# x stays transposed from attention to mixer: halves joined by a copy in SBUF, inverse sums as rows, one program without a barrier

### Which function is being tuned?

```python
q_pool = q.reshape(B, H, S // 2, 2, D).mean(axis=3)
scores = q_pool @ k.transpose(0, 1, 3, 2) / np.sqrt(D)
attn = np.exp(scores - scores.max(-1, keepdims=True))
attn = attn / (attn.sum(-1, keepdims=True) + 1e-9)
x = (attn @ v).transpose(0, 2, 1, 3).reshape(B, 576, 512)

h = np.maximum(x @ w_in, 0.0)                    # [512, 1024]
u, v = h[..., :512], h[..., 512:]
v_n = (v - mean(v)) / np.sqrt(var(v) + 1e-6)
v_s = einsum('ts,bsd->btd', w_spatial, v_n) + b_spatial[None, :, None]
x = (u * v_s) @ w_out
# then 8 experts: each token goes to its argmax expert, or to that of the
# token before it where its local gate is >= 0.5
out[b, s] = p[e] * (np.maximum(x[b, s] @ w1[e], 0) @ w2[e])
```

### What was edited?

`out_t` is no longer turned back. A DMA copies its partitions 64 to 127 (the low half) to a buffer `moved` on partitions 0 to 63, VectorE adds the two in place, for each head of the pair by itself, and the sum is stored by channels. The nine columns of sums get 1e-9 added, are inverted on VectorE, turned once per pair on TensorE and stored as rows. q is loaded in an order of rows in which queries stay in sequence. The mixer loads x by channels into two slots, loads the inverse rows to all partitions of a head, multiplies on GpSimd, and has no turns of x; the splits read SBUF. There is one block for all three stages: the `late` parts of the mixer (loads, normalisation and splits of the first two tiles of batch 0, and the low parts of w_in) run inside attention's last pair, and waits on semaphores of attention stand where the barrier was.

```diff
-                elif n == 8:
-                    move_sums(1, j)
-                if n >= NT - KD and not after:
+            if n < 3 and not after:
...
+                for k in ((0,), (1,), (2, 3))[n]:
                     high(win_h[:, k], stage[:, k * DF:(k + 1) * DF], s["win_hi"])
+            if n > SHARED and not after:
+                late(n)
...
-            def fold(g):
-                for i, n in enumerate(FOLDS[g]):
-                    mm = nc.tensor.transpose(misc[:, i * P:(i + 1) * P], out_t[:, n * P:(n + 1) * P], ident)
-                    mm.then_inc(s["fold_done"], 1)
+        def turn_inverse(j):
+            pe.wait_ge(s["inverse_ready"], j + 1)
+            nc.tensor.transpose(misc[0:NT, 0:P], inverse[:], ident).then_inc(s["inverse_turned"], 1)
...
+        def move(j, side):
+            first, last = ((0, T), (T, 2 * T))[side]
+            sp.wait_ge(s["acc_evac"], 4 * j + 2 * side + 3)
+            sp.dma_start(moved[:, first:last], out_t[DH:P, first:last]
+                         ).then_inc(s["b_moved" if side else "a_moved"], 16)
+        def store_a(j):
+            sp.wait_ge(s["a_added"], j + 1)
+            sp.dma_start(x_dram[j, 0], out_t[0:DH, 0:T]).then_inc(s["a_stored"], 16)
...
+        def acc_out(g, pair):
+            if g in (0, 2):
+                stored, count = (("a_stored", 16), ("b_stored", 32))[g // 2]
+                act.wait_ge(s[stored], count * pair + 1)
...
-            def fold_evac(g, pair):
-                nc.vector.tensor_reduce(
-                    x_pair[:, t:t + 2, 1 + par * DH:1 + (par + 1) * DH],
-                    misc[:, i * P:(i + 2) * P].rearrange("p (t h d) -> p t d h", t=2, h=2), AX.X, ALU.add
-                ).then_inc(s["fold_evac"], 1)
+        def invert_sums(j):
+            nc.vector.reciprocal(inverse[:], sums[:]).then_inc(s["inverse_ready"], 1)
+        def add_moved(j, side):
+            first, last = ((0, T), (T, 2 * T))[side]
+            dve.wait_ge(s["b_moved" if side else "a_moved"], 16 * (j + 1 + side))
+            nc.vector.tensor_tensor(out_t[0:DH, first:last], out_t[0:DH, first:last], moved[:, first:last],
+                                    ALU.add).then_inc(s["b_added" if side else "a_added"], 1)
...
+            if n == 0 and before:
+                invert_sums(j - 1)
+                add_moved(j - 1, 0)
+            elif n == 4:
+                add_moved(j - 1, 1)
...
-        for k in range(KD):
-            mm = nc.tensor.transpose(x_bank(t)[:, k * P:(k + 1) * P], x_in[:, t, k, 1:P + 1], ident)
-            mm.then_inc(s["x_turned"], 1)
...
+        def load_x(b, t):
+            rows = rows_of(t)
+            if t >= 2 or not (isinstance(b, int) and b == 0):
+                sp.wait_ge(s["x_lo"], QT * b + max(t - 1, 0))
+            sp.dma_start(x_part(t, 0), xd[b, :, :, t * P:t * P + rows]).then_inc(x_loaded[t], 16)
+            for par in range(2):
+                first = (t + par * QT) * P if t < QT - 1 else t * P + par * REM
+                sp.dma_start(x_part(t, 1)[par * DH:(par + 1) * DH],
+                             inv_d[b, :, first:first + rows].unsqueeze(0).to_broadcast([DH, KD, rows])
+                             ).then_inc(x_loaded[t], 16)
+        def normalise(b, t):
+            pool.wait_ge(x_loaded[t], 48 * (b + 1))
+            nc.gpsimd.tensor_tensor(x_part(t, 0), x_part(t, 0), x_part(t, 1), ALU.mult).then_inc(s["x_normed"], 1)
...
+        def late(n):
+            k = n - QT
+            cols = slice(FH, DF)
+            nc.gpsimd.tensor_tensor(win_l[:, k, cols], win_raw[:, k, cols], win_h[:, k, cols].bitcast(F32),
+                                    ALU.subtract).then_inc(s["win_lo_v"], 1)
+            if n in (QT + 1, QT + 2):
+                normalise(0, n - QT - 1)
...
         def v_tile(b, t):
             if t == 0 and isinstance(b, int) and b == 0:
-                pe.wait_ge(s["win_lo"], 1)
+                pe.wait_ge(s["win_lo_v"], KD)
+                pe.wait_ge(att["neg_done"], 9 * PAIRS)
```

More of the change, by code:

```diff
@@ L143, in attention @@
     out_t = sb("out_t", [P, NT * P])
+    moved = sb("moved", [DH, NT * P])
     neg_max = sb("neg_max", [P, 3])
     row_sum = sb("row_sum", [P, NT])
-    x_pair = sb("x_pair", [P, QT - 1, XW])
-    x_rest = sb("x_rest", [P, DH + 2])
+    sums = sb("sums", [P, NT])
+    inverse = sb("inverse", [P, NT])
+    inverse_t = sb("inverse_t", [NT, P])
     pad_row = sb("pad_row", [P, ROW])
@@ L214, in extra @@
             return None
[L215 to L220, removed]
-            return None
-        pair = j - 1 if n < AHEAD else j
-        return job + (None, pair, "fold_evac", 4 * pair + job[1] + 1)
+        if n >= AHEAD and not after:
+            return None
+        pair = j + 1 if n >= AHEAD else j
+        return job + (pair, "prep_evac", prep_number(pair, *job[1:]) + 1)
     def extra_before(j, n, slot, before, after):
@@ L737, in mixer_and_routing, with sync_program, load_kq, load_v @@
-def mixer_and_routing(nc, ctx, x_dram, consts, stage, shared, w_spatial, b_spatial, w_out,
+    def sync_program(sp, late):
+        def load_kq(par, head):
+            sp.dma_start(k_nat[par][:], k_d[head]).then_inc(k_loaded[par], 16)
+            src = q_d[head]
+            sp.dma_start(
+                q_nat[par][:, par:par + SHARED],
+                src[0:2 * MAIN].rearrange("(t p r) d -> p t r d", t=SHARED, r=2),
+            ).then_inc(q_loaded[par], 16)
+            if par == 1:
+                for i in range(2):
+                    sp.dma_start(
+                        q_nat[1][i * REM:(i + 1) * REM, 0],
+                        q_d[head - 1 + i][2 * MAIN:].rearrange("(p r) d -> p r d", r=2)
+                    ).then_inc(q_loaded[1], 16)
+        def load_v(par, head):
+            sp.dma_start(v_nat[par][:], v_d[head]).then_inc(v_loaded[par], 16)
+        def move(j, side):
[6 more added lines that the diff above has]
+            sp.dma_start(x_dram[j, 0], out_t[0:DH, 0:T]).then_inc(s["a_stored"], 16)
+        def store_b(j):
+            sp.wait_ge(s["b_added"], j + 2)
+            sp.dma_start(x_dram[j, 1, :, MAIN:T], out_t[0:DH, T:T + REM]).then_inc(s["b_stored"], 16)
+            sp.dma_start(x_dram[j, 1, :, 0:MAIN], out_t[0:DH, T + REM:2 * T]).then_inc(s["b_stored"], 16)
+        def store_inverse(j):
+            sp.wait_ge(s["inverse_evac"], j + 1)
+            sp.dma_start(inv_dram[j], inverse_t[:]).then_inc(s["inverse_stored"], 16)
+        for par in range(2):
+            load_kq(par, par)
+            if par == 0:
+                sp.dma_start(consts[:], shape_consts).then_inc(consts_loaded, 16)
+        for par in range(2):
+            load_v(par, par)
+        sp.dma_start(stage[:].rearrange("p (k n) -> p k n", k=KD), w_in.rearrange("(k p) n -> p k n", p=P)
+                     ).then_inc(s["win_loaded"], 16)
+        for stored in ("a_stored", "b_stored", "inverse_stored"):
+            sp.sem_inc(s[stored], 1)
+        for par in range(2):
+            sp.wait_ge(s["split_done"], par + 1)
+            load_kq(par, 2 + par)
+        sp.wait_ge(s["v_split"], 1)
+        load_v(0, 2)
+        def pair(j, before, two_after, after):
+            if before:
+                store_a(j - 1)
+            if two_after:
+                sp.wait_ge(s["split_done"], 2 * j + 3)
+                load_kq(0, 2 * j + 4)
+            if before:
+                move(j - 1, 1)
+                store_inverse(j - 1)
+            if after:
+                sp.wait_ge(s["v_split"], 2 * j + 2)
+                load_v(1, 2 * j + 3)
+            if before:
+                store_b(j - 1)
+            if two_after:
+                sp.wait_ge(s["split_done"], 2 * j + 4)
+                load_kq(1, 2 * j + 5)
+            if not after:
+                late(0)
+            move(j, 0)
+            if two_after:
+                sp.wait_ge(s["v_split"], 2 * j + 3)
+                load_v(0, 2 * j + 4)
+        pair(0, False, True, True)
+        with sp.Fori(1, PAIRS - 2) as j:
+            pair(j, True, True, True)
+        pair(PAIRS - 2, True, False, True)
+        pair(PAIRS - 1, True, False, False)
+        move(PAIRS - 1, 1)
+        late(1)
+        store_a(PAIRS - 1)
+        store_inverse(PAIRS - 1)
+        store_b(PAIRS - 1)
+        late(2)
@@ new lines, in tensor_program, with prep, turn_q, do_extra @@
+    def tensor_program(pe):
+        def prep(par, m, bank=misc):
+            for i in range(3):
+                mm = nc.tensor.transpose(bank[:, i * P:(i + 1) * P], k_parts[par][:, 3 * m + i].bitcast(F32),
+                                         ident)
+            mm.then_inc(s["prep_done"], 1)
+        def turn_q(out, i):
+            return nc.tensor.transpose(out, q_sums[:, i].rearrange("p s d -> p (s d)"), ident)
+        def turn_inverse(j):
+            pe.wait_ge(s["inverse_ready"], j + 1)
+            nc.tensor.transpose(misc[0:NT, 0:P], inverse[:], ident).then_inc(s["inverse_turned"], 1)
+        def do_extra(j, n, slot, before, after):
```

(268 more changed lines are left out.)

737 lines of the change are left out of this document (216 added, 521 removed).

### What does the profiler show before the change?

One profiled execution on the slowest core, in us unless ns is written; L12 is line 12 of the kernel. 1 busy time (PEld: TensorE's weight loads), 2 busy tenths in 40 slices (PEclk: granted clock), 3 DMA queues, 4 the chain that ended last, 5 costly groups with the idle time before them and its releaser, 6 DMA issues.

```text
span 1160.3 us, 23393 instructions
## 1 busy us (share of the span) xinstructions
PE 1083.1 (93%) x7145; PEld 993.7 (86%) x7146; DVE 714.6 (62%) x1269; ACT 595.7 (51%) x1168; POOL 574.2 (49%) x733
## 2 busy tenths in 40 slices
PE   6999999999999999999599999999939999899997
PEld 5999999999999999999489998989827787687875
DVE  3888888888888888888444272735626532733422
ACT  4777787777777777777152323324304322623211
POOL 5888888888988888887321030210213301411210
PEclk9999999999999999999799999999959999999999
DMA  6445543345554334433330104020237412530110
GB/s 200 143 154 162 151 129 123 109 146 152 162 162 140 119 105 132 152 121 102 90 97 1 42 19 136 0 78 2 77 139 271 156 36 67 210 125 28 36 46 23
DMA packets 68160, 126.06 MB, mean 109 GB/s; under 512 B 8286, under 2 KB 19678, under 8 KB 68128
## 3 DMA queue, kind: packets, MB, share of 16 engines
q1 hardware_dynamic: 38768, 53.13, 14.9%
q10 hardware_dynamic: 23376, 52.59, 14.4%
q0 software_dynamic: 5984, 19.95, 4.8%
HBM read 69.29 MB, written 57.40 MB: 109 GB/s over the span
## 4 chain that ended last, share of the span: by engine, by line
PE 40%; DVE 4%; DMA 2%; issue 2%; DVEq 1%; ACT 1%; POOL 1%; SPq 0%; POOLq 0%; ACTq 0%
PE second_ps L1715 10%; PE wide L958 8%; PE first_ps L1707 8%; PE tall L958 5%; PE tall L1027 3%; PE smalls L1027 3%; PE ht_ps L1699 1%; PE xt_ps L1692 1%; DVEq L1581 1%; DMA x_and_u<-moe_w 1%; DMA w_raw<-moe_w 1%; PE smalls L1098 1%; PE smalls L949 0%; DMA x_and_u<-x_heads 0%; DVE val L1420 0%
## 5 line engine op out<-in xcount | busy, mean ns | idle before, releaser
L674 DVE TENSOR_SCALAR_CACHE_REDUCE probs<-scores 128x1152 f32<-128x1152 f32 x144 | 195.3, 1356 | 80.0 <-PE scores L496 80.0
L496 PE MATMUL scores<-k_t,q_t 128*128 128x384 f32 x960 | 197.4, 343 | 3.6 <-DVE q_t L679 1.9
L503 PE MATMUL ring<-consts,probs 128*128 128x128 f32 x1296 | 181.1, 273 | 1.2 <-DVE pt_l L726 1.2
L605 ACT ACTIVATE probs<-probs,neg_max 128x1152 f32<-128x1152 f32 x144 | 180.8, 1256 | 0.4 <-DVE probs L674 0.3
L643 ACT CAST pt_h<-ring 128x384 fp32r<-128x384 f32 x288 | 138.7, 482 | 79.3 <-PE ring L503 76.0
L521 PE MATMUL acc<-pt_h,v_parts 128*128 128x256 f32 (+1 forms) x576 | 171.1, 319 | 4.6 <-POOL pt_l L347 4.1
L496 PEld LDWEIGHTS scores<-k_t,q_t 128*128 128x128 f32 x960 | 163.5, 190 | 5.2 <-issue 2.3
L521 PE MATMUL acc<-pt_l,v_parts 128*128 128x256 f32 (+1 forms) x576 | 157.5, 295 | 0.0
L503 PEld LDWEIGHTS ring<-consts,probs 128*128 128x128 f32 x1296 | 150.6, 141 | 6.9 <-issue 3.2
L347 POOL TENSOR_TENSOR pt_l<-mid,pt_h 128x384 fp32r<-128x384 f32 x144 | 145.7, 1012 | 12.0
L726 DVE TENSOR_TENSOR pt_l<-ring,pt_h 128x384 fp32r<-128x384 f32 x288 | 145.6, 547 | 0.0
(11 more groups left out here) (241 smaller groups left out, 2444.2 us busy)
## 6 DMA issues: line engine op xcount, KB each, us to landing
sorted_tokens<-pad_row ACTq DMA_DIRECT2D x16, 2570.0 KB, 11.4
x_and_u<-moe_w POOLq DMA_DIRECT2D x10, 1024.0 KB, 7.3
k_nat<-k SPq DMA_DIRECT2D x32, 288.0 KB, 2.8
v_nat<-v SPq DMA_DIRECT2D x32, 288.0 KB, 4.5
q_nat<-q SPq DMA_DIRECT2D x32, 256.0 KB, 3.0
w_raw<-moe_w ACTq DMA_DIRECT2D x3, 2048.0 KB, 9.4
rows_in<-sorted_tokens SPq DMA_DIRECT2D x23, 257.0 KB, 2.7
x_heads<-x_pair SPq DMA_DIRECT2D x16, 260.0 KB, 2.3
```

The costliest lines, as they stand in the source:

```text
L496: mm = nc.tensor.matmul(scores[:, c, 0:CK], q_t[:, side, n + par], k_t[par][:, c * CK:(c + 1) * CK], start=(i == 0), stop=(i == len(terms) ...
L503: mm = nc.tensor.transpose(ring[c][:, i * P:(i + 1) * P], probs[n % 3][:, c, i * P:(i + 1) * P], ident)
L605: nc.scalar.activation(probs[n % 3][:], probs[n % 3][:], ACT.Exp, bias=neg_max[:, n % 3:n % 3 + 1], scale=-1.0, accum_out=row_sum[:, n:n + ...
L674: nc.vector.tensor_scalar(probs[n % 3][:], scores[:, :, 0:CK], -0.5 * DH ** -0.5, None, ALU.mult, ALU.min, accum_out=neg_max[:, n % 3:n % ...
```

### How long did it take before?

| | |
|---|---|
| median of 3 runs | 1164.11 us (1160.85 to 1164.44) |
| the profiled execution's own time | 1161.99 us |
| span of its profile | 1160.3 us |
| TensorE matmul busy | 1083.1 us, 93% |
| VectorE busy | 714.6 us, 62% |
| ScalarE busy | 595.7 us, 51% |
| GpSimd busy | 574.2 us, 49% |
| chain that ended last, by engine | TensorE 40%, VectorE 4%, DMA 2% |
| GpSimd's subtraction, 128x384 into `pt_l` | 144 times, mean 1012 ns |

### Faster or slower?

The edit hardly moved the run time (-0.35%).

| | before | after |
|---|---|---|
| median | 1163.47 us (9 runs) | 1159.63 us (9 runs, 1155.37 to 1160.84) |
| ratio | | 0.9965, 95% interval 0.9953 to 0.9977 |
| profiled execution, own time | 1161.99 us | 1160.34 us |
| its span | 1160.3 us | 1158.7 us |

What follows compares the result with a forecast made beforehand. The prediction took TensorE to set the pace where the change acts. Gains of 14 + 15 + 8 = 37 us from 1164.1 gave 1127; 1 us for uncovered waits made it 1128 us, range 1119 to 1141.

Steps and rivals of the forecast that it cites:

- 14 us from fewer turns in attention: Attention on TensorE: 144 turns back go, 16 turns of inverse sums come; 128 fewer at 0.11 us give 14 us.
- 15 from the border between attention and mixer: Between attention and mixer: 14 us from an earlier first value tile, 2 from the clock, 1 taken back; net 15.
- 8 from the mixer without turns of x: Mixer: 20 groups of turns dropped at 0.44 us, 9 us, of which 8 counted as two lay in the standstill.
- less 1 for new waits: Whole kernel: 1 us added to the time for waits that shorter TensorE work uncovers.
- a trade against the four reductions that fell away: VectorE in attention: four reductions a pair traded for two additions of 64x576 and small pieces; no new wait expected.
- The way to a slower kernel: Attention: late moves, stores, additions hold VectorE and ScalarE 3 us a pair; 48 us lost, about 1175 us; slower: 0.03.
- the first value tile starts 14 us sooner: Border: first value tile starts at 558, when the last weighing is through, instead of 572.09, saving 14 us.
- the other tiles lose 1 us: Border: tiles 2 to 4 of x are loaded late through two slots; 1 us taken back.
- The clock: Border on TensorE: no standstill keeps the clock up; first twelve matmuls take 2.8 instead of 4.98 us, gaining 2 us.

### Why the prediction missed: the additions held the ring, and the border had other queues

The forecast was 1128 us, from 1164: 14 us from fewer turns in attention, 15 from the border between attention and mixer, 8 from the mixer without turns of x, less 1 for new waits. Measured were 1159.63 us against 1163.47, ratio 0.9965.

**Main cause: the two additions per pair on VectorE.** The prediction held them to be a trade against the four reductions that fell away, with no new wait. That step failed. They stand between the reduction of the scores and the copy that empties a PSUM bank of the ring of transposed probabilities, and TensorE waits for that bank: 12.3 us of such waits in 400 us of attention, none in the kernel before. A pair went from 33.6 us to 33.9 or 34.4 instead of down to 32.6. With the additions left out, and the rest of the change in place, the kernel took 1132.36 us, a ratio of 0.9745 to the kernel before, and a pair was 1.0 us shorter than before, so the turns themselves were priced well (0.9 us a pair). With the same additions moved behind the last subtraction of tiles 1 and 5, where VectorE would have waited for scores, it took 1136.6 us (0.9776), with pairs of 32.75 us. So about 23 of the missing 32 us (1159.63 less 1136.6, from two sets of runs) hang on the place of two instructions. TensorE had nothing to spare: in the kernel before it was busy 99% of the time from 100 to 500 us.

**Why they are long.** The reductions that they replaced read PSUM and took 0.42 us. The additions read two SBUF operands of 64x576; alone they take 0.75 us; where a GpSimd instruction on SBUF had begun first they took 1.20 or 2.03. Cut to 64x1 they still took 0.60 or 1.43 us, as long as what was left of GpSimd's instruction, and the kernel took 1142.16 us: 9.8 us more than without them, most of it waiting, as such a column took 0.15 us with no GpSimd instruction running. The Trainium skill, "SBUF — State Buffer", under Terms, says that VectorE and GpSimd arbitrate for a shared port pair that is held for the full instruction, "the loser **fully blocks**". The trace agrees: 1.43 us for one column beside GpSimd's 1.42, and GpSimd's next subtraction at 1.92 instead of 1.42 us behind a full addition. But contention is not the whole cause: in the shifted place the additions took 1.47 and 2.15 us, longer still, and cost almost nothing.

**The way to a slower kernel, as it was put, did not happen.** It was that moves, stores and additions come late because their DMAs queue, and hold VectorE and ScalarE by 3 us a pair. The moves landed in 2.3 us in the median; in the pairs no addition waited for one, and ScalarE waited for no store. The additions were suspected for their data, but their price came from where they stand in VectorE's order.

**The border: 15 us forecast, 3.7 measured in the profiles.** Two steps failed: that the first value tile starts 14 us sooner, with the last weighing, and that the other tiles lose 1 us. Counted from the start of the last pair, the first value matmul came at 45.7 us instead of 56.4, a gain of 10.7; from there to the gates it took 24.4 us instead of 17.3, a loss of 7.0, of which 6.8 are the two waits told below.

From the start of the last pair to the end of its weighing it took 45.9 us instead of 39.9: three of the four subtractions for w_in and two normalisations stand ahead of GpSimd's last low part of the probabilities, and the last weighing waited 2.94 us for that low part. The value tiles then had a wait of 3.81 us for tile 2, whose loads stood behind the last move in SyncE's order, and the gates one of 2.99 us, since TensorE there waited for two memsets and a copy that VectorE does behind the last tile's statistics. These are the waits of TensorE from 520 to 600 us in the kernel after (us in total, times, longest; 4.2 is the sum of three waits, the 2.94 us among them):

```profile
PE acc L519 <- POOL pt_l L361: 4.2, 3, 2.9
...
PE tall L1001 <- DVE x_parts L1339: 3.8, 1, 3.8
...
PE wide L1001 <- DVE tokens L1494: 3.0, 1, 3.0
```

Two of these causes were taken away by themselves. With the w_in subtractions moved from GpSimd to VectorE, the loads put ahead of the last move in SyncE's order, and with the additions in their first place, the kernel took 1159.23 us (0.9976, interval 0.9958 to 0.9993). The last weighing then ended 41.7 us after the last pair's start, but the low part of tile 2 waited in VectorE's order, behind the last addition and seven memsets, so TensorE stood still for 4.15 us ahead of tile 2. With these two, VectorE's order and the early wait at the gates all changed, on top of the shifted additions, the kernel took 1128.24 us, 8.4 us less than with the shift alone; the border was 4.9 us shorter in the profiles, and where the rest came from is not shown. That it reached the forecast number doesn't make the forecast sound: it took three orders and a wait that the change did not have.

The clock was also counted wrongly. It was to stay up as TensorE no longer stands still, and to bring 2 us. But TensorE was busy for only 2.06 of the 5 us from 565 to 570, and the granted clock read 0.65 there and 0.66 from 570 to 575; it read 0.52 from 580 to 585, behind the wait for tile 2 (1.2 GHz is 0.50, 2.4 GHz is 1.00). The sixty value matmuls took 24.4 less 6.8 us of waits, about 17.6 us, where those of the next batch, at 1.00, took 13.64.

**The mixer: the sum came out, its parts did not.** 8 us were forecast from the turns of x, at 0.44 us for each group of four. From the first gate matmul to the end of the span it took 563.0 us instead of 570.9, 7.9 us less. But only 15 of the 20 groups of turns lay in that stretch, 6.6 us at that price, so part of the agreement is luck. The five value tiles of a batch now follow each other without a turn:

```profile
637.23 13.64 PE tall L1001 x60
```

This is the chain of waits of the kernel after; before, groups of 0.44 us stood between groups of 2.80. The steps from the second batch to the third and from the third to the fourth took 61.8 and 60.5 us instead of 65.0 each. The 4.5 us of the last are twice the 2.2 us of turns in a batch: two waits of TensorE, 0.69 and 1.01 us, fell away there too. What follows the fourth batch's first value matmul was 2.5 us shorter. Against this, the first batch lost: from the first gate matmul to the second batch's first value matmul it took 41.4 us instead of 39.1, as the granted clock fell once more while TensorE was fully busy (its last wait ahead of that, of 1.39 us, ended at 612.67; the fence shows the kernel after):

```profile
620.00:625.00 5.00, 5.00 (x29) 5.00 (x29) 1.15 (x3) 0.87 (x2) 2.43 (x2) 0.62 0.46 129
625.00:630.00 5.00, 5.00 (x29) 5.00 (x29) 0.70 (x1) 0.00 (x0) 0.11 (x1) 0.70 0.00 0
```

The granted clock is the third number from the end. Ninety `wide` matmuls took 14.43 us there and 12.02 in the kernel before, whose clock read 1.00 at this place behind a wait of the same length. In each of the five other kernels with the change it fell there too, its lowest reading over 5 us lying between 0.50 and 0.81. What makes it fall was not tried.

**What is not from the change.** The first pair took 33.27 us in the profiled execution of the changed kernel, against 30.72 before. With the same code for the first pair, the kernel with the w_in work and SyncE's order changed took 30.64 us: its matmuls of the scores ran 1.34 us a group at 18 us, where those of the changed kernel ran 2.29 at 20 us. Those 2 to 3 us come and go between executions. So do the two lengths of a pair, 33.9 and 34.4 us, by whether VectorE's addition or GpSimd's subtraction begins first. What decides that was not tried.

### What carries over to other kernels?

An engine that is 83% busy, as VectorE was here from 100 to 500 us in the kernel before, has no free 17% at every place in its order: ask, for a new instruction, which release it delays and whether the pacing engine waits for that release, and put it where its engine waits anyway. Here an instruction on VectorE with two SBUF inputs beside a busy GpSimd cost up to GpSimd's running instruction more than its own length (1.43 us instead of 0.15 for one column), and one with an input in PSUM did not. Where work is drawn forward into the end of a stage, go through the order of every queue, SyncE's too, up to the first instruction that the pacing engine waits for; each delay taken away uncovers the next.

### What did the runs show of the hardware?

A one-column addition on VectorE (64x1, both inputs in SBUF) took 1.43 us beside a GpSimd subtraction of 1.42 us and 0.15 us without one. The holding went both ways: GpSimd's subtraction of 128x576, 1.43 us in the kernel before, took 2.04 us where VectorE's addition of 0.75 us had begun just ahead of it. GpSimd's one-input instruction was held too: `k_parts` from `k_nat` took 1.20 us behind an addition and 0.68 without one. VectorE's subtractions with one input in PSUM kept 0.54 or 0.55 us each (1.00 or 1.01 for two) beside GpSimd throughout. TensorE's granted clock fell to 0.62 from 620 to 625 us although TensorE was busy without a gap in that slice.
